# Sink attention with two MLPs: scores as one product over keys laid in line, first transposition ahead of the scores, loads and last tiles reordered

## What was changed

- The keys of a batch lie in line in SBUF, each block followed by the 4 sinks, with a slot of zeros ahead of the first block; the scores of half a block and one head are one product of 196 columns in place of two of 128 and 68. The mask, the transposed pieces (now columns 0 to 127 or 0 to 67, and 68 to 195, which overlap) and the laid values follow that order; rows of zeros in the laid values cover the overlap. VectorE sets the zeros and ones at the start.
- `turn_half(i - 1, 0)` stands ahead of `scores(i)` in every block (before, only in block 1), and `copy_half(NB - 1, 0)` ahead of `head(0)` on ScalarE.
- The first block's queries are loaded from ScalarE's queue; the loads of block 2 are issued before the sinks and coefficients; the sinks are loaded in a function of their own.
- The last two tiles of the second MLP go bank by bank: banks 0 to 2 of both, then bank 3 of both; the last output tile is copied and stored in two halves, the second from ScalarE's queue.

```diff
@@ -39,7 +39,8 @@
     HB = BLK // 2
     PART = HB + NS
     COLS = BLK + PART
-    KSEG = 2 * PART
+    KSEG = BLK + NS
+    LATE = COLS - BLK
     TOKENS = BATCH * SEQ
     DM = HEADS * D
     KT = DM // 128
@@ -78,12 +79,12 @@
         idle = sb("idle", [128, 256], f32r)
 
         att = ExitStack()
-        k_sb = sb("k_sb", [128, NT, PAIRS, KSEG], scope=att)
+        k_sb = sb("k_sb", [128, PAIRS, NT + 1, KSEG], scope=att)
         q_sb = sb("q_sb", [128, QB, PAIRS, BLK], scope=att)
         mask = sb("mask", [128, 3, COLS], bf16, scope=att)
         p_sb = sb("p_sb", [128, PB, HEADS, COLS], scope=att)
         v_sb = sb("v_sb", [128, VB, HEADS, VD], scope=att)
-        vp_sb = sb("vp_sb", [PART, VB, 2, HEADS, VD], scope=att)
+        vp_sb = sb("vp_sb", [128, VB, 2, HEADS, VD], scope=att)
         ident = sb("ident", [128, 128], scope=att)
         pt_sb = sb("pt_sb", [128, PTB // 2, 2, 2, 2, 2, HB], scope=att)
         nmax = sb("nmax", [128, PB, HEADS], scope=att)
@@ -240,7 +243,7 @@
                 t = i % NT
                 if i >= NT:
                     sp.wait_ge(scored, PAIRS * min(t + 2, NT))
-                sp.dma_start(k_sb[:, t], k_f[i]).then_inc(k_in[t], 16)
+                sp.dma_start(k_sb[:, :, t + 1], k_f[i]).then_inc(k_in[t], 16)
                 if i >= QB:
                     sp.wait_ge(scored, PAIRS * (i - QB + 1))
                 sp.dma_start(q_sb[:, i % QB], q_f[i]).then_inc(q_in[i % QB], 16)
@@ -255,9 +258,15 @@
 
                 here = t * BLK
                 sp.dma_start(v_sb[:, u], heads(here, here + BLK)).then_inc(v_in[u], 16)
+
+            def load_sinks(i):
+                b, t = divmod(i, NT)
+                u = i % VB
                 if t < VB:
-                    for j in range(2):
-                        sp.dma_start(vp_sb[HB:PART, u, j, :, 0:D], heads(0, NS)[:, :, 0:D]).then_inc(v_in[u], 16)
+                    sinks = v_t[b, 0:NS, :].rearrange("p (h d) -> p h d", d=VD)[:, :, 0:D]
+                    sp.wait_ge(zeros_ready, 4)
+                    for j, rows in enumerate((slice(HB - NS, HB), slice(HB, PART))):
+                        sp.dma_start(vp_sb[rows, u, j, :, 0:D], sinks).then_inc(v_in[u], 16)
 
             def load_weights(m, f):
                 n = w_tile(m, f)
@@ -266,19 +275,20 @@
                 src = (w_in_1, w_out_1, w_in_2, w_out_2)[m]
                 sp.dma_start(raw[:, n % RAWS], src[f, :, :]).then_inc(raw_in[n % RAWS], 16)
 
-            for j in range(4):
-                dst, src = ((k_sb, k_f), (q_sb, q_f))[j % 2]
-                sp.dma_start(dst[:, 0, HALVES[j // 2]], src[0, :, HALVES[j // 2]]).then_inc(first_in[j], 16)
+            for j in range(2):
+                sp.dma_start(k_sb[:, HALVES[j], 1], k_f[0, :, HALVES[j]]).then_inc(first_in[2 * j], 16)
             load_qk(1)
             load_v(0)
+            load_qk(2)
+            load_sinks(0)
             sp.dma_start(coef[:, 0:4], coef_a.partition_broadcast(128)).then_inc(coef_in, 16)
             sp.dma_start(coef[:, 4:6], coef_b.partition_broadcast(128)).then_inc(coef_in, 16)
-            load_qk(2)
             n = 0
             for i in range(2, NB):
                 if i + 1 < NB:
                     load_qk(i + 1)
                 load_v(i - 1)
+                load_sinks(i - 1)
                 while n < w_pace(i):
                     load_weights(*W_ORDER[n])
                     n += 1
@@ -288,9 +298,11 @@
 
             for n in range(NC * 4):
                 sp.wait_ge(o_copied[n % 4], n // 4 + 1)
-                sp.dma_start(out[n * 128:(n + 1) * 128, :], out_tile(n)).then_inc(stored[n % 4], 16)
+                cols = slice(0, DM // 2 if n == NC * 4 - 1 else DM)
+                sp.dma_start(out[n * 128:(n + 1) * 128, cols], out_tile(n)[:, cols]).then_inc(stored[n % 4], 16)
             for j in range(4):
                 sp.wait_ge(stored[j], 16 * NC)
+            sp.wait_ge(half_stored, 16)
 
 
         @block.gpsimd
@@ -307,30 +319,34 @@
 
             low, high, every = slice(0, HB), slice(HB, BLK), slice(0, 3)
             keep(low, every, slice(0, BLK), ALU.is_gt, 0, 1, -1)
-            keep(low, every, slice(BLK, BLK + HB), ALU.is_ge, 0, -1, 1)
-            keep(low, slice(1, 2), slice(BLK + HB, COLS), ALU.is_ge, 0, -1, 1)
-            keep(high, every, slice(0, BLK), ALU.is_ge, HB, -1, 1)
-            keep(high, every, slice(BLK, BLK + HB), ALU.is_gt, 0, 1, -1)
+            keep(low, slice(1, 2), slice(BLK, KSEG), ALU.is_ge, 0, -1, 1)
+            keep(low, every, slice(KSEG, COLS), ALU.is_ge, 0, -1, 1)
+            keep(high, every, slice(0, HB), ALU.is_gt, 0, 1, -1)
+            keep(high, every, slice(PART, COLS), ALU.is_ge, HB, -1, 1)
             pool.wait_ge(consts, 7)
 
-            nc.gpsimd.memset(mask[low, 0, 0:BLK], MASKED).then_inc(consts, 1)
-            nc.gpsimd.memset(mask[low, 0, BLK:BLK + NS], 0.0).then_inc(consts, 1)
-            nc.gpsimd.memset(mask[low, 0, BLK + HB:COLS], MASKED).then_inc(consts, 1)
-            nc.gpsimd.memset(mask[high, 0, BLK:COLS], MASKED).then_inc(consts, 1)
-            pool.wait_ge(consts, 11)
+            nc.gpsimd.memset(mask[low, 0, 0:KSEG], MASKED).then_inc(consts, 1)
+            nc.gpsimd.memset(mask[low, 0, KSEG:KSEG + NS], 0.0).then_inc(consts, 1)
+            nc.gpsimd.memset(mask[high, 0, 0:PART], MASKED).then_inc(consts, 1)
+            pool.wait_ge(consts, 10)
 
             nc.gpsimd.affine_select(out=ident[:], in_=ident[:], compare_op=ALU.not_equal, fill=1.0, base=0,
                                     pattern=[[-1, BLK]], channel_multiplier=1).then_inc(consts, 1)
 
-            nc.gpsimd.memset(vp_sb[:, :, :, :, D:VD], 1.0).then_inc(v_laid, 1)
+            pool.wait_ge(consts, CONSTS)
+            pool.wait_ge(zeros_ready, 4)
+            nc.gpsimd.affine_select(out=vp_sb[0:HB, :, 0, :, D], in_=vp_sb[0:HB, :, 0, :, D], compare_op=ALU.is_gt, fill=1.0,
+                                    base=HB - NS, pattern=[[0, VB], [0, HEADS]], channel_multiplier=-1).then_inc(v_laid, 1)
+            pool.wait_ge(v_laid, 1)
 
             def lay_values(i):
                 u = i % VB
                 pool.wait_ge(v_in[u], v_loads(i))
                 nc.gpsimd.memset(v_sb[:, u, :, D:VD], 1.0).then_inc(v_laid, 1)
-                nc.gpsimd.tensor_copy(vp_sb[0:HB, u, 0, :, 0:D], v_sb[0:HB, u, :, 0:D]).then_inc(v_laid, 1)
+                pool.wait_ge(v_laid, laid(i) - 1)
+                nc.gpsimd.tensor_copy(vp_sb[HB:128, u, 0, :, 0:D], v_sb[0:HB, u, :, 0:D]).then_inc(v_laid, 1)
+                pool.wait_ge(v_laid, laid(i))
                 if i % NT < NT - 1:
-                    pool.wait_ge(v_laid, laid(i))
                     nc.gpsimd.tensor_copy(vp_sb[0:HB, (i + 1) % VB, 1, :, 0:D], v_sb[HB:BLK, u, :, 0:D]).then_inc(v_laid, 1)
                     pool.wait_ge(v_laid, laid(i) + 1)
 
@@ -382,6 +398,8 @@
             def scores(p):
                 i, g = divmod(p, PAIRS)
                 b, t = divmod(i, NT)
+                if p == 0:
+                    pe.wait_ge(zeros_ready, 1)
                 if i == 0 and g % 2 == 0:
                     pe.wait_ge(first_in[g], 16)
                     pe.wait_ge(first_in[g + 1], 16)
@@ -391,20 +409,13 @@
                 if i > 0 and g % 2 == 0:
                     pe.wait_ge(masked, 2 * (p + 2 - PAIRS))
 
-                near = t - 1 if t else t
                 for half in range(2):
                     outs = slice(HB * half, HB * (half + 1))
+                    first = KSEG * t + HB * half
                     for a in range(2):
                         rows = slice(D * a, D * (a + 1))
-                        keys = k_sb[rows, t if half else near, g, :].rearrange("p (j k) -> p j k", k=PART)[:, :, 0:HB]
-                        nc.tensor.matmul(ps[outs, s_bank(p, a), s_cols(p, 0, BLK)].rearrange("p (j k) -> p j k", k=HB),
-                                         q_sb[rows, i % QB, g, outs], keys, start=True, stop=True)
-                for half in range(2):
-                    outs = slice(HB * half, HB * (half + 1))
-                    for a in range(2):
-                        rows = slice(D * a, D * (a + 1))
-                        keys = k_sb[rows, near, g, PART:KSEG] if half else k_sb[rows, t, g, 0:PART]
-                        last = nc.tensor.matmul(ps[outs, s_bank(p, a), s_cols(p, BLK, COLS)], q_sb[rows, i % QB, g, outs], keys,
+                        keys = k_sb[rows, g].rearrange("p t c -> p (t c)")[:, first:first + COLS]
+                        last = nc.tensor.matmul(ps[outs, s_bank(p, a), s_cols(p, 0, COLS)], q_sb[rows, i % QB, g, outs], keys,
                                                 start=True, stop=True)
                 last.then_inc(scored, 1)
 
@@ -425,9 +436,10 @@
                 pe.wait_ge(p_ready, 2 * (p + 1))
                 t_bank("p", p)
                 for a in range(2):
-                    for j, (c, end) in enumerate(((0, BLK), (BLK, COLS))):
+                    for j in range(2):
```

(81 more changed lines are left out.)

## What the kernel has to compute

```python
def _attn_ref(q, k, v, n_sink, window):          # batch 2, heads 8, seq 768, head_dim 64; n_sink 4, window 128
    scores = scale * np.matmul(q, k.transpose(0, 1, 3, 2))
    keep = is_sink | in_window                    # rel = query - key; in_window: 0 <= rel < window
    scores = np.where(keep, scores, -1000000000.0)
    a = np.exp(scores - np.max(scores, axis=-1, keepdims=True))
    a = a / (np.sum(a, axis=-1, keepdims=True) + 1e-09)
    return np.matmul(a, v)

def _moe_ref(x, w_in, w_out, a, b):               # 1536 tokens, d_model 512, d_ff 2048
    h = x @ w_in
    P = a[0] + a[1] * h + a[2] * h**2 + a[3] * h**3
    Q = 1.0 + np.abs(b[0]) * np.abs(h) + np.abs(b[1]) * h**2
    return (P / (Q + 1e-6)) @ w_out

def _moe2_ref(x, w_in, w_out):
    h = np.maximum(x @ w_in, 0.0)
    return h * h @ w_out
```

## Where the time went without the edit

| what | us |
|---|---|
| median of 3 runs (611.55 to 613.76) | 613.65 |
| the profiled execution's own time, its span | 614.05, 612.3 |
| TensorE busy, VectorE busy, ScalarE busy (shares of the span) | 98%, 64%, 50% |
| chain that ended last: TensorE | 94% |
| first scores start; scores of the blocks 1, 2, 3, 4 start | 3.62; 7.74, 12.14, 20.79, 26.81 |
| key load of block 2: issued from, landed | 6.52, 11.31 |
| `up(0, 0)` of the first MLP starts, after the scores of all 12 blocks | 76.16 |
| TensorE waits in 0 to 90: for issue; for ScalarE's copy of a transposed half | 3.4; 1.5 |
| last product ends; last copy of an output tile starts, ends | 608.96; 609.00, 609.60 |

### Its profile

How to read it: one execution, slowest core, us unless ns; L and a number is a source line. 1 busy time by engine, 2 the same in 40 slices (tenths; PEclk the granted TensorE clock), 3 DMA queues, 4 the chain that set the end, 5 groups by cost and what they waited for, 6 DMA issues and landing times.

```text
span 612.3 us, 10596 instructions
## 1 busy us (share of the span) xinstructions
PE 600.3 (98%) x4220; PEld 496.4 (81%) x4220; DVE 390.7 (64%) x741; ACT 305.7 (50%) x533; POOL 147.9 (24%) x170
## 2 busy tenths in 40 slices
PE   7998999999999999999999999999999999999997
PEld 6877888777888888888888888888888888888886
DVE  4678889999999998879998664444222222222222
ACT  5786875767787777667776341222222222212221
POOL 3777914221000000000004578874000000000000
PEclk9899999999999999999999999999999999999999
DMA  6577521111000000000001233330010000100001
GB/s 216 195 222 230 166 60 52 52 35 52 1 1 1 1 0 2 0 2 0 1 1 35 70 98 92 101 89 0 1 69 1 0 1 0 71 1 0 1 0 69
DMA packets 17185, 30.44 MB, mean 50 GB/s; under 512 B 2544, under 2 KB 3056, under 8 KB 17136
## 3 DMA queue, kind: packets, MB, share of 16 engines
q1 hardware_dynamic: 17136, 29.76, 15.8%
HBM read 26.61 MB, written 3.15 MB: 49 GB/s over the span
## 4 chain that ended last, share of the span: by engine, by line
PE 94%; issue 3%; ACT 2%; SPq 1%; DMA 1%
PE ps L502 43%; PE ps L520 22%; PE ps L542 21%; PE ps L460 3%; PE ps L432 2%; PE ps L400 1%; ACT pt_sb L613 1%; PE ps L469 1%; DMA k_sb<-in_k_f_dram 1%; PE ps L407 0%; ACT p_sb L606 0%; SPq L271 0%; SPq L260 0%; ACT raw L716 0%; SPq L274 0%
## 5 line engine op out<-in xcount | busy, mean ns | idle before, releaser
L502 PE MATMUL ps<-x_hi,wi_hi 128*128 128x512 f32 x384 | 150.2, 391 | 0.0
L502 PE MATMUL ps<-x_hi,wi_lo 128*128 128x512 f32 x384 | 150.0, 391 | 0.0
L502 PE MATMUL ps<-x_lo,wi_hi 128*128 128x512 f32 x384 | 149.4, 389 | 0.0
L865 DVE TENSOR_TENSOR g_lo<-pv,g_hi 128x512 fp32r<-128x512 f32 x48 | 35.3, 735 | 172.0 <-ACT g_hi L705 172.0
L705 ACT ACTIVATE g_hi<-pv 128x512 fp32r<-128x512 f32 x48 | 30.4, 633 | 198.3 <-PE ps L542 190.4
L520 PE MATMUL ps<-g_hi,wo 128*128 128x512 f32 x384 | 127.4, 393 | 0.5
L542 PE MATMUL ps<-wo,g_hi 128*128 128x512 f32 x384 | 126.1, 390 | 0.0
L520 PEld LDWEIGHTS ps<-g_hi,wo 128*128 128x128 f32 x384 | 72.1, 188 | 18.5 <-issue 3.6
L502 PEld LDWEIGHTS ps<-x_lo,wi_hi 128*128 128x128 f32 x384 | 72.5, 189 | 15.3
L502 PEld LDWEIGHTS ps<-x_hi,wi_lo 128*128 128x128 f32 x384 | 72.1, 188 | 15.1
L542 PEld LDWEIGHTS ps<-wo,g_hi 128*128 128x128 f32 x384 | 72.1, 188 | 15.1
(11 more groups left out here) (64 smaller groups left out, 795.1 us busy)
## 6 DMA issues: line engine op xcount, KB each, us to landing
raw<-in_w_in_dram SPq DMA_DIRECT2D x32, 256.0 KB, 3.0
raw<-in_w_out_dram SPq DMA_DIRECT2D x32, 256.0 KB, 2.7
v_sb<-in_v_t_dram SPq DMA_DIRECT2D x12, 264.0 KB
out_dram<-raw SPq DMA_DIRECT2D x12, 256.0 KB, 2.3
k_sb<-in_k_f_dram SPq DMA_DIRECT2D x11, 272.0 KB, 4.9
q_sb<-in_q_f_dram SPq DMA_DIRECT2D x11, 256.0 KB, 5.1
k_sb<-in_k_f_dram SPq DMA_DIRECT2D x2, 136.0 KB, 2.2
q_sb<-in_q_f_dram SPq DMA_DIRECT2D x2, 128.0 KB, 2.7
```

The costliest lines, as they stand in the source:

```text
L502: last = nc.tensor.matmul(ps[:, bank, :], wt[:, f, w], xt[:, d, t], start=(k == 0), stop=(k == 3 * KT - 1))
L865: nc.vector.tensor_tensor(g_lo[:, n % 2, :], pv[:, n % 2, :], fl(g_hi[:, n % 2, :]), ALU.subtract).then_inc(glo2_done, 1)
```

## Measured

The edit hardly moved the run time (+0.41%).

The change made the kernel slower: 615.41 us median of 11 runs (614.93 to 616.57) against 613.58 us of 11 runs before (610.38 to 615.32), a ratio of the means of 1.0041 with a 95% interval of 1.0024 to 1.0057. The profiled execution took 615.37 us with a span of 613.6 us; that of the kernel before, with its span of 612.3, had taken 614.05, somewhat above its median.

The account below looks back on a forecast made before the run. TensorE, never idle after about 80 us, was taken to bound the kernel, so only attention and tail could move the end. Terms: -2.8 - 0.3 + 1.4 - 0.6 - 0.4 = -2.7, about 611.0 us, 8 in 10 between 608.0 and 614.0.

Parts of the forecast that it names:

- the price of the moved transposition: Attention stage: moving each first transposition ahead of the scores loses 1.4 us over nine blocks, gains 0.6 in the last.
- The loop: Steady attention blocks: transposition 0.6, scores 1.4, weighing 1.1, to copy's end 3.0, hand-overs 0.2; 6.3 us against 6.15.
- the last transposition: Last attention block: the moved transposition takes 0.6 us out of a wait.
- One product in place of two: Attention scores: 196 columns cost the same as 128 and 68; half the instructions, worth perhaps 0.3 us in all.
- Fill: First attention blocks: earlier key load and less clock loss start the fourth block's scores at about 18.0, gaining 2.8 us.
- the waiting time would take in the second block's first transposition: Start of attention: the third block's 1.08 us wait for keys absorbs the moved transposition.
- End: Tail: three of the last four output tiles finish earlier, the last is stored in halves; 0.4 us less.
- The other side: Attention: clock low through the start, new 0.7 us wait atop present ones; some 619 us; slower by over 0.5%: 0.08.

## Review

### Why the prediction was wrong

The forecast was 611.0 us (608.0 to 614.0), faster by 2.7 us; the kernel took 615.41 us, 1.8 us slower than before. The step that failed is the price of the moved transposition: 1.4 us lost over nine blocks less 0.6 at the end, 0.8 in all, where it cost 8 to 9.

**Main cause.** The first transposition of each block, moved ahead of the next block's scores, overwrites two PSUM banks that ScalarE still has to copy out, and that copy stands in ScalarE's queue behind two exponentials which wait for VectorE: for its masks of the scores just computed and, between them, its normalisations of an earlier block. TensorE, VectorE and ScalarE become one loop of 6.44 us a block. With this one move taken back and all else of the change kept, the kernel took 606.7 us, 1.0% below the kernel before, and blocks came at 5.74 us; with this move alone made in the kernel before, it took 621.26 us against 612.78. With TensorE's order left and only ScalarE's copy issued ahead of those exponentials, it took 608.79 us and blocks came at 5.82 us.

**The loop: right mechanism, price far too low.** The forecast saw this loop and gave it 6.3 us a block against 6.15 before, a loss of 1.4 us over nine blocks, less 0.6 for the last transposition. Two sizes were off. The loop took 6.44 us: it does not run through the end of TensorE's weighing (the product with the values), as the forecast had it, but through VectorE's queue, where four masks and two normalisations stand in a row (46.68 to 49.30 in one block). And 6.15 was the wrong number to set it against. That average held waits for issue (3.4 us in the first 90 us, time in which TensorE waited for nothing that the profile shows) which the rest of the change largely removes. Against the 5.74 us of a block with the transposition put back the loop costs 0.70 us, and it runs from the second block, ten periods long: 7.0 us. The whole move was worth 8.9 us of span (613.6 against 604.7); most of what is left stands ahead of the loop, where the third block's scores began at 13.49 in place of 11.14. Made alone in the kernel before, it cost 8.5 us.

**One product in place of two: gain far too small.** The columns cost the same, as forecast (1.56 us for four pairs in one product, 1.58 in two). But "half the instructions, worth perhaps 0.3 us" was wrong: with the transposition put back, splitting the products again, and nothing else, raised the kernel from 606.7 to 611.1 us, and TensorE's waits for issue from 0.2 to 1.7 us. The row to read was the 3.4 us for issue, among the waits of the kernel before. That the waits for issue carry all of this gain is not shown: they account for a part of the 4.4 us only. In the changed kernel little of this gain is to be seen, because the loop holds the blocks at 6.44 us however early TensorE is done.

**Fill: the gain is real, and the loop took it.** The forecast was that earlier loads and a clock that stays up would bring the fourth block's scores to 18.0 us instead of 20.79. With the transposition put back they began at 16.97, and putting the old order of loads back as well moved them to 19.59 and cost 2.05 us of the median. In the changed kernel they began at 19.94. What failed here is that the waiting time would take in the second block's first transposition: this transposition itself waited 1.64 us, until 12.88, for a copy that ScalarE reached only after 14 exponentials and an earlier copy, busy without a pause since 5.92. The keys were no longer what the third block waited for; their load was issued at 3.58 us in place of 6.52, 2.9 us earlier where 3.4 was forecast.

**End: right.** 0.4 us was forecast for the last tiles; the stretch from the last product to the end of the span is 0.3 us shorter.

**The other side.** Some 619 us, with the clock low and the new wait on top of the others, was named as the way to a slower kernel. It was the nearer picture, though the clock that it supposed low stood at 1.00. That the total missed by only 4.4 us is in part luck: the gains, put at 3.5 us together, came to 6.1 without the move (612.78 to 606.7), which hid a part of its price.

### What to carry to other kernels

An instruction moved ahead on one engine takes along all that its buffer waits for: follow that wait through the other engines' queues, in their order, back to the instruction itself, and add up the loop. Set the loop against the block as it will be after the rest of the change, not against today's average, and price parts of a joint change one by one: here a gain of 6.1 us (612.78 to 606.7 without the move) was hidden by a move that cost 8.5 when it was made alone (612.78 to 621.26). A gap that repeats ahead of the same instruction in each block is the sign. The Trainium skill, "Perfetto Trace Analysis", Optimization Strategy, says that the same gap repeating on the engine that should be saturated can mean too few buffers. This trace has such a gap, 12 waits of 11.6 us together for two banks that hold one half at a time; no run here gave it more banks, and issuing ScalarE's copy ahead of the two exponentials took all but 1.5 us of these waits away without them.

### What the runs showed of the hardware that was not expected

- The number of TensorE instructions cost time though they are short and overlap: doubling the score instructions at the same columns cost 4.4 us, and the waits for issue went from 0.2 to 1.7 us. The count alone does not set these waits: two kernels with the one product had 0.8 and 1.2 us of them, each in a single profiled run. The instruction queue moved 33 packets of 16 KB each (0.54 MB) in the kernel before, 30 in the changed one and 33 again with the scores split. The Trainium skill, "Runtime: NRT & Kernel Launch", Instruction fetch mechanics, describes instruction memory as refilled in blocks of 16 KiB and says the fetch is hidden by the pace of issue. The packet size agrees with that; the waits of 3.4 us for issue in the kernel before do not look hidden, but that they are waits for the fetch is an inference no run here isolates.
- With the transposition put back and the old order of loads, the granted clock was 0.60 between 12 and 16 us, after TensorE had waited 1.32 us for keys; from 14 to 16 us it was 0.50, the lower level, 1.2 GHz. It stayed at 1.00, 2.4 GHz, in the changed kernel, where TensorE waited 1.64 us at nearly the same place for a copy, and also with the transposition moved alone, with the old loads and a wait of 1.69 us. So the length of one wait did not decide it here, and in the changed kernel the clock would perhaps have stayed up without the early loads too; which difference decided it no run here isolates.
